# Hash-bucket attention and two MLP layers: the four projection dots of a head pair are stacked by q and k, accumulated on 64 partitions, and spread over four steps

### What does this kernel compute?

```python
def _attn_ref(q, k, v, proj):                     # q, k, v: (2, 8, 768, 64); proj: (64, 6)
    q_bits = (np.einsum('bhsd,dk->bhsk', q, proj) > 0).astype(np.int64)
    k_bits = (np.einsum('bhsd,dk->bhsk', k, proj) > 0).astype(np.int64)
    q_bucket = np.sum(q_bits * powers, axis=-1)
    k_bucket = np.sum(k_bits * powers, axis=-1)
    mask = q_bucket[:, :, :, None] == k_bucket[:, :, None, :]
    scores = np.where(mask, scale * np.matmul(q, k.transpose(0, 1, 3, 2)), -1e9)
    scores = scores - np.max(scores, axis=-1, keepdims=True)
    attn = np.exp(scores)
    attn = attn / (np.sum(attn, axis=-1, keepdims=True) + 1e-09)
    return np.matmul(attn, v)
# x = attention output as (1536, 512)
# MLP 1: h = x @ w_in (512 x 2048); g = P(h) / (Q(h) + 1e-6); x = g @ w_out
# MLP 2: h = x @ w_in; g = h - tanh(h); out = g @ w_out
```

### What does the change do?

The dots of q and k no longer write four strips of 32 partitions of aux_ps (one for q or k and each half of the sequence). For each half, the dots of q and k accumulate into the same 64 partitions: proj_bd is 64 columns wide, with the q projections in the first 32 and the k projections in the last 32, and zeros elsewhere. The bits tile is 64 x 768 in place of 128 x 384, and it is made in two operations, one for each half; the patterns have two blocks in place of four. The dots of pair p + 2 begin with one in step 11 and end with three in steps 0, 1 and 2 of the next pass; bits are made in steps 0 and 2, and the masks in steps 3, 4, 5 and 6. A preparation uses aux_ps ten times in place of nine.

```diff
-AUX_USES = 9
+AUX_USES = 10
-AUX_DVE = 3
+AUX_DVE = 4
...
-        bits = sb(att, "bits", [P, HALF], BF16)
+        bits = sb(att, "bits", [2 * KB, S], BF16)
-        pats = sb(att, "pats", [P, 4, P], BF16)
+        pats = sb(att, "pats", [2 * KB, 2, P], BF16)
-        proj_bd = sb(att, "proj_bd", [P, 2, KB], F32)
+        proj_bd = sb(att, "proj_bd", [P, 2, 2 * KB], F32)
...
-        HOT_STEPS = {1: (0, 0), 2: (0, 1), 4: (1, 0), 5: (1, 1)}
...
-        def pe_dots(eng, b):
-            eng.wait_ge(sems["aux_act"], act_turn(b, 1, 1))
-            for x in range(2):
-                for h in range(2):
-                    o = (2 * x + h) * KB
-                    mm = eng.matmul(aux_ps[o:o + KB, 0:HALF], proj_bd[:, x, :],
-                                    turned[x][:, h * HALF:(h + 1) * HALF], start=True, stop=True)
-            mm.then_inc(sems["aux"], 1)
+        def pe_dot(eng, b, x, h):
+            hs = slice(h * HALF, (h + 1) * HALF)
+            if x == 0:
+                if h == 0:
+                    eng.wait_ge(sems["aux_act"], act_turn(b, 1, 1))
+                else:
+                    eng.wait_ge(sems["aux_dve"], dve_dot(b, 0))
+            mm = eng.matmul(aux_ps[0:2 * KB, 0:HALF], proj_bd[:, x, :], turned[x][:, hs],
+                            start=x == 0, stop=x == 1)
+            if x == 1:
+                mm.then_inc(sems["aux"], 1)
...
-            eng.matmul(aux_ps[:, 0:HALF], pats[:, 2 * x + h, :], bits[:, :],
+            eng.matmul(aux_ps[:, 0:HALF], pats[:, x, :], bits[:, h * HALF:(h + 1) * HALF],
                        start=True, stop=True).then_inc(sems["aux"], 1)
...
-                if prepare and n in HOT_STEPS:
-                    pe_hot(eng, p + 1, *HOT_STEPS[n])
+                if prepare and n < 3:
+                    pe_dot(eng, p + 1, (n + 1) % 2, (n + 1) // 2)
+                if prepare and 3 <= n < 7:
+                    pe_hot(eng, p + 1, (n - 3) // 2, (n - 3) % 2)
                 if turn and 7 <= n < 11:
                     pe_turn(eng, p + 2, (n - 7) // 2, (n - 7) % 2)
                 if turn and n == 11:
-                    pe_dots(eng, p + 2)
+                    pe_dot(eng, p + 2, 0, 0)
...
-                if prepare and n in HOT_STEPS and HOT_STEPS[n][0] == 1:
-                    act_hot_k(eng, p + 1, HOT_STEPS[n][1])
+                if prepare and n in (5, 6):
+                    act_hot_k(eng, p + 1, n - 5)
...
-        def dve_bits(eng, b):
-            eng.wait_ge(sems["aux"], aux_dot(b))
-            eng.tensor_scalar(bits[:, :], aux_ps[:, 0:HALF], 0.0, None, ALU.is_gt
-                              ).then_inc(sems["aux_dve"], 1)
+        def dve_bits(eng, b, h):
+            eng.wait_ge(sems["aux"], aux_dot(b, h))
+            eng.tensor_scalar(bits[:, h * HALF:(h + 1) * HALF], aux_ps[0:2 * KB, 0:HALF], 0.0,
+                              None, ALU.is_gt).then_inc(sems["aux_dve"], 1)
...
-                if prepare and n in HOT_STEPS and HOT_STEPS[n][0] == 0:
-                    dve_hot_q(eng, p + 1, HOT_STEPS[n][1])
-                if turn and n == 11:
-                    dve_bits(eng, p + 2)
+                if prepare:
+                    if n in (3, 4):
+                        dve_hot_q(eng, p + 1, n - 3)
+                    if n in (0, 2):
+                        dve_bits(eng, p + 1, n // 2)
...
-                pe_dots(eng, 1)
+                pe_dot(eng, 1, 0, 0)
```

### Where does the old version spend its time?

How to read it: one execution, slowest core, us unless ns; L and a number is a source line. 1 busy time by engine, 2 the same in 40 slices (tenths; PEclk the granted TensorE clock), 3 DMA queues, 4 the chain that set the end, 5 groups by cost and what they waited for, 6 DMA issues and landing times.

```text
span 811.8 us, 11859 instructions
## 1 busy us (share of the span) xinstructions
PE 776.2 (96%) x3840; PEld 646.4 (80%) x3840; DVE 551.4 (68%) x892; ACT 476.3 (59%) x922; POOL 118.0 (15%) x104
## 2 busy tenths in 40 slices
PE   4699999999999799999999999999999999999998
PEld 1489899898898678887888888888888888888886
DVE  0489899989998699999888898975433322223222
ACT  2498888888897588778666766664432222222221
POOL 3305435525508200000000000000000000000000
PEclk9999999999999999999999999999999999999999
DMA  7676776767665160000000033321000100001001
GB/s 159 142 178 141 167 168 155 165 146 169 133 159 157 50 207 1 1 1 1 1 1 13 1 90 92 105 84 34 1 1 1 52 1 1 0 1 52 0 1 52
DMA packets 65402, 58.49 MB, mean 72 GB/s; under 512 B 31824, under 2 KB 50512, under 8 KB 65360
## 3 DMA queue, kind: packets, MB, share of 16 engines
q1 hardware_dynamic: 65360, 57.95, 28.2%
HBM read 29.57 MB, written 3.19 MB: 40 GB/s over the span
## 4 chain that ended last, share of the span: by engine, by line
PE 67%; DVE 17%; DMA 5%; issue 5%; SPq 4%; ACT 2%; POOL 1%; DVEq 0%; ACTq 0%; POOLq 0%
PE acc L578 28%; PE h_ps L549 27%; PE slot L220 3%; PE turn_ps L282 3%; DMA kA<-k_hot 3%; PE pv_ps L266 2%; PE pv_ps L268 2%; DVE row_min L380 2%; DVE pt_lo L427 2%; DVE sqr L683 2%; DVE pol L704 2%; DVE pol L696 1%; DVE pol L690 1%; DVE pol L715 1%; DMA softmax_scale<-row_inv 1%
## 5 line engine op out<-in xcount | busy, mean ns | idle before, releaser
L549 PE MATMUL h_ps<-x_hi,win_lo 128*128 128x512 f32 x384 | 151.8, 395 | 1.8 <-DVE win_lo L736 1.8
L549 PE MATMUL h_ps<-x_lo,win_hi 128*128 128x512 f32 x384 | 152.0, 396 | 0.0
L549 PE MATMUL h_ps<-x_hi,win_hi 128*128 128x512 f32 x384 | 151.7, 395 | 0.0
L599 ACT ACTIVATE g_hi<-pol 128x512 fp32r<-128x512 f32 x96 | 60.9, 634 | 131.8 <-PE acc L578 105.0
L728 DVE TENSOR_TENSOR g_lo<-pol,g_hi 128x512 fp32r<-128x512 f32 x96 | 65.9, 686 | 101.1 <-ACT g_hi L599 100.9
L427 DVE TENSOR_TENSOR pt_lo<-turn_ps,pt_hi 128x384 fp32r<-128x384 f32 x192 | 97.9, 551 | 12.5 <-ACT pt_hi L360 10.7
L360 ACT ACTIVATE pt_hi<-turn_ps 128x384 fp32r<-128x384 f32 x192 | 84.0, 489 | 24.6 <-PE turn_ps L282 23.4
L380 DVE TENSOR_REDUCE row_min<-slot 128x1 f32<-128x768 f32 x96 | 90.6, 943 | 6.9 <-PE slot L220 6.9
L336 ACT ACTIVATE E<-slot,row_min 128x768 f32<-128x768 f32 x96 | 87.3, 910 | 8.8 <-DVE row_min L380 8.8
L549 PEld LDWEIGHTS h_ps<-x_hi,win_lo 128*128 128x128 f32 x384 | 72.4, 189 | 19.0 <-DVE win_lo L736 2.2
L549 PEld LDWEIGHTS h_ps<-x_lo,win_hi 128*128 128x128 f32 x384 | 72.5, 189 | 16.9
(11 more groups left out here) (76 smaller groups left out, 1354.4 us busy)
## 6 DMA issues: line engine op xcount, KB each, us to landing
win_raw<-in_moe_w_in SPq DMA_DIRECT2D x32, 256.0 KB, 3.1
wout_raw<-in_moe_w_out SPq DMA_DIRECT2D x32, 256.0 KB, 2.7
q_nat<-in_q SPq DMA_DIRECT2D x16, 192.0 KB, 3.5
k_nat<-in_k SPq DMA_DIRECT2D x16, 192.0 KB, 3.6
v_nat<-in_v SPq DMA_DIRECT2D x8, 384.0 KB, 4.8
qA<-q_hi SPq DMA_DIRECT2D x16, 192.0 KB, 2.5
qB<-q_hi SPq DMA_DIRECT2D x16, 192.0 KB, 3.0
qB<-q_lo SPq DMA_DIRECT2D x16, 192.0 KB, 3.2
```

The lines of the kernel that those rows point to most:

```text
L549: mm = eng.matmul(h_ps[t % 4][:, :], w[:, ws], columns(x, kt, c), start=kt + n == 0, stop=kt == KT - 1 and n == 2)
L599: eng.activation(g_hi[:, t % TEMPS, :], pol[:, t % TEMPS, :], ACT.Copy).then_inc(mlp_sems["g_hi"], 1)
```

### How fast was the old version?

| what | value |
|---|---|
| time, median of 3 runs | 815.26 us (813.59 to 816.87) |
| profiled execution: its own time, and its span | 813.59 us, 811.8 us |
| TensorE (PE) busy in the span | 776.2 us, 96% |
| VectorE (DVE) busy | 551.4 us, 68% |
| ScalarE (ACT) busy | 476.3 us, 59% |
| GpSimd (POOL) busy | 118.0 us, 15% |
| granted TensorE clock, mean | 0.995 of full speed |

### What was expected?

TensorE and VectorE were both taken as nearly full in attention; net 1.2 to 1.8 us over seven preparing pairs (8 to 12 us) plus about 1 us in the prologue gave +10 us, 825 us, range 817 to 834.

### Faster or slower?

New time over old: 1.0232, so slower.

| | before | after |
|---|---|---|
| time, median | 814.73 us | 834.21 us |
| profiled execution: its own time, and its span | 813.59 us, 811.8 us | 832.54 us, 830.7 us |
| TensorE busy | 776.2 us | 803.9 us |
| VectorE busy | 551.4 us | 557.1 us |

The ratio is 1.0232 with a 95% interval of 1.0207 to 1.0256: the changed kernel is 19.5 us slower, by the medians of four runs each (the ratio is taken over all the runs). The direction was forecast; the size, 10 us, was half of it, and the median lies at the upper end of the range (834), 0.2 us above it, less than the 1.6 us by which the runs differ.

A forecast was written before the change was run, and what follows sets the result against it.

The forecast's parts named there:

- some 1.5 us: Attention part, each of seven preparing pairs: net added time after all terms, put at 1.2 to 1.8 us.
- The dots no longer overlap, 1.9 us more per pair: TensorE, attention: four dots side by side cost 0.78 us; four serial at 0.68 us each cost 2.7, 1.9 more.
- Step 11 gets shorter by 0.1 us on TensorE: Step 11, losing its block of dots and bits: some 0.1 us less on TensorE, 0.55 us less on VectorE.
- About 1 us of TensorE gaps per pair that the spread dots fill: TensorE, attention: about 1 us of gaps per pair that the spread dots can fill, set against the added work.
- An average of 19.5 in 20 us over the pair: TensorE, attention: busy 19.5 us of a 20 us stretch, so nearly every microsecond added is paid.
- About 1 us in the prologue: Prologue: dots run serially there too and the second pair's leave, about 1 us added.
- 0.55 us more per pair: VectorE, steps 0 and 2: one 548 ns bits operation becomes two, not shortened by half the partitions, 0.55 us more.
- The predicted 8.3 us for steps 3 to 5: VectorE, steps 3 to 5: both q_hot join the denominators and an x_pair, 8.3 us of work where 7.6 pass today.
- The mask transfer, under 0.5 us per pair: Mask transfer: k_hot ready a step (2.4 us) later, but its issue already waits behind others; under 0.5 us per pair.

### Why was the prediction right in direction and half in size?

**The main cause.** The changed kernel is 19.5 us slower (834.2 against 814.7) because the four projection dots of a pair no longer run side by side in the TensorE array. Four dots into four strips of 32 partitions took 0.78 us together; a single dot, in its own step, holds TensorE 0.79 us and makes its step about 0.98 us longer, since the weights around it are not loaded ahead. Three such steps more are 2.9 us a pair, and a pair went from 29.07 to 32.14. Two runs close it in from both sides. The kernel before, with only the dots pulled apart and the later mask steps that this needs, took 831.7 us, 17.6 more (the later mask steps alone cost 3.3). The changed kernel with VectorE's bits and query-mask operations cut to a few columns still took 830.9 us, and its first three steps, the dot steps, the same 9.05 us against 6.56 before the change. In reverse, with TensorE's dots put back side by side and only the masks and bits in their new steps, the kernel took 822.1 us.

**The sum for a pair.** The prediction had 1.9 us for the dots, less about 1 us that gaps would take up, plus 0.55 us for VectorE, some 1.5 us. The runs show 2.9, less 0.15, plus at most 0.3: the measured 3.07. Two terms were mis-sized on the low side, the lone dot and the gaps, and they are the missing half.

**"The dots no longer overlap, 1.9 us more per pair": right in mechanism, too small.** It priced a lone dot at its two passes, 0.68 us. A step with a lone dot takes 3.05 us; a step with neither dot nor mask took 2.05 to 2.06 in the kernel in which only the masks had moved, so the dot costs 0.98 to 1.00. The missing 0.3 us is in the weight path: its loads stood idle 0.17 us before the dot and 0.60 us beside it. With the projection weights padded by zero columns, so that the dot has the 128 x 128 shape of its neighbours, each dot step became 0.34 us shorter and the kernel 10.2 us faster than with the masks alone padded (822.0 against 832.2). The Trainium skill, TensorEngine Tiling (Array Packing), Key Properties, says "Mode switching requires drain: Changing tiling mode (not just tile) drains the TensorE"; the 0.17 us gaps beside the small tiles, and their absence once padded, agree. The same 0.3 us was in the kernel before too, but once a pair and not four times.

**"Step 11 gets shorter by 0.1 us on TensorE": wrong.** Steps 9 to 11 took 7.81 us before and after: three dots out of four were free, and taking them out gave nothing. The Trainium skill, TensorE: Matmul & The Clock Gate, Part 3 on packing small matmuls, says that tiles at different positions run concurrently, and states 2.38 times for three column tiles; here four took 0.78 us and one alone 0.76 us, a factor of 3.9.

**"About 1 us of TensorE gaps per pair that the spread dots fill": right in amount, wrong on where.** Before, TensorE was idle 0.46 us in steps 3 to 5 and 0.25 us in steps 6 to 8, but busy 6.56 of 6.56 us in steps 0 to 2, where three of the four dots went and added 2.49 us. One gap was there that the busy time hides: step 0 took 2.20 us before, 0.15 more than the same work elsewhere, since a v product waited for VectorE's x_pair. A dot in step 0 cost 0.84 us more than that, in steps 1 and 2 about 1 us: 0.15 us of the gaps was all that the dots filled. An average of 19.5 in 20 us over the pair did not tell this; the windows by stage did.

**"About 1 us in the prologue": right.** The first pair's transposes began at 35.16 us in place of 33.82, 1.3 us later.

**VectorE, "0.55 us more per pair": real, but mostly hidden behind TensorE.** Of the 3.07 us a pair, 0.29 went away when VectorE's bits and query masks, the old part with the new, were cut to a few columns; the new work costs at most that. With TensorE's dots as before and only VectorE's new schedule the kernel took 822.1 us, 8.0 more: 3.3 from the later masks (817.5 us alone), the other 4.7 from a second bits operation and from moving both out of step 11; these two were not separated. In steps 9 to 11 of the kernel before VectorE was busy 7.05 of 7.81 us, with TensorE as the bound, so a bits operation there cost nothing; in steps 3 to 5 it was busy 7.40 of 7.59. In the changed kernel the long dot steps give VectorE its time back: with the dots apart the pair took 32.05 us with one bits operation and 32.14 with two. So 8.0 and 17.6 don't add up; each stage takes the longer of the two engines' times. The predicted 8.3 us for steps 3 to 5 were 7.94 in the changed kernel, and 9.23 where VectorE's schedule stood alone, with less time in the steps ahead of them.

**"The mask transfer, under 0.5 us per pair": right, and it even gave something back.** No pair of the changed kernel waits for it. Before, two of the five pairs from the second to the sixth did: their last window took 9.00 and 8.69 us in place of 7.81. The chain of the kernel before, in the first of them:

```profile
79.81 5.84 DMA kA<-k_hot
85.65 0.04 issue
85.69 0.98 PE slot L220 x4
```

The scores at 85.69 follow the landing of the mask copy. In the changed kernel the pair is 3 us longer, and no such wait is left. How much of that is the longer pair and how much another order of the transfers was not separated. The two waits were 2.1 us, so the five pairs grew by 13.2 us and not by five times 3.07. With the masks later alone, at 30.09 us a pair, the waits were gone as well, and with VectorE's whole schedule one pair still had one (9.13 us).

**A cost that doesn't show.** A step with a 64-row mask matmul takes 2.52 us, with 128 rows 2.23. But padded to 128 rows the kernel took 832.2 us, with the same ratio to the kernel before (1.0237 against 1.0232): TensorE then waited 0.44 us a pair for VectorE's q_hot, and steps 3 to 6 took 10.16 us either way. With VectorE's work cut and 64 rows kept they took 10.11, so the two engines are level there.

### What carries over to other kernels?

Before matmuls that write different partition strips are separated, widened or made to accumulate, see from their start times whether they overlap; if they do, as the four here did, price the group as one and each matmul taken out of it as one more. A small-shaped matmul among full ones cost here 0.3 us more than its columns; keep such matmuls together, or try padding them to the neighbours' shape if they must stand alone. Cut a loop into windows by stage and ask in each which engine is the bound: slack in one stage pays for nothing that is put into another. And look at the weight loads too: TensorE's busy time hid both the gaps around the small dots and the wait in step 0.

### What was not expected of the hardware?

- A 384-column fp32 matmul with 128 output columns was cheaper than the same with 64 or 32: among 128 x 128 neighbours its step took 2.70 us, with 64 columns 3.05 and with 32 columns 3.01.
- Four 32-column dots took as long as one: 0.78 us together, 0.76 us for one alone.
- A bf16 mask matmul of 128 x 384 added 0.17 us to its step with 128 rows (2.23 against 2.06), 0.46 us with 64 (2.52).
